# Ten late tiles instead of eight in a mixture-of-experts kernel, and table constants made earlier

## The edit

`LATE` goes from 8 to 10, which makes `bulk` 31. `COMBINE` places the 18 combinations in the second to fifth late tile (4, 5, 5, 4) in place of the second to sixth (2, 4, 5, 4, 3). The eleven VectorE instructions that make the table constants move from behind the last dense group to a place ahead of the first. GpSimd scatters the last group ahead of the last four weight chunks of the set it is splitting, not behind them. The scratch space for the late tiles' gate indices is another part of memory. One more thing follows from `LATE`: `ZEROED` becomes 19.

```diff
--- before.py
+++ after.py
@@ -54,14 +54,14 @@
 ROWS = NE * CAP + P
 MINT = 2 * TOK // P
 YT = MINT + NE
-LATE = 8
+LATE = 10
 ZERO_ROW = YT * P
 ZEROED = YT - MINT + LATE + 1
 XW = DM + 4
 MAXT = 48
 RING_Y = 12
 BACK = 4
-COMBINE = (0, 2, 4, 5, 4, 3, 0, 0)
+COMBINE = (0, 4, 5, 5, 4, 0, 0, 0, 0, 0)
 assert sum(COMBINE) == NTILE and len(COMBINE) == LATE
 RING = 3
 
@@ -503,9 +503,9 @@
                     split_chunk(3, c - 4)
                 if c == 9:
                     scatter(GROUPS - 2)
+            scatter(GROUPS - 1)
             for c in range(CPW - 4, CPW):
                 split_chunk(3, c)
-            scatter(GROUPS - 1)
             for n in range(4, SETS):
                 for c in range(CPW):
                     split_chunk(n, c)
@@ -925,10 +925,6 @@
             dve.wait_ge(s_yzero, 16 * (ZEROED + 1))
             dve.wait_ge(s_const, 13)
             dve.tensor_copy(zeros[:, DM:XW].bitcast(I32), tok[:, NTILE:NTILE + 1].to_broadcast([P, XW - DM])).then_inc(s_zero, 1)
-            group(0, False)
-            with dve.Fori(1, GROUPS) as g:
-                group(g, True)
-
             n = [0]
 
             def step(ins):
@@ -945,6 +941,10 @@
             step(dve.tensor_scalar(shift, iota_e[:, :], float(CAP), None, ALU.mult))
             step(dve.tensor_tensor(t_tri[:, :, :], iota_e[:, :, None].to_broadcast([P, NE, NE]),
                                    iota_e[:, None, :].to_broadcast([P, NE, NE]), ALU.is_ge))
+
+            group(0, False)
+            with dve.Fori(1, GROUPS) as g:
+                group(g, True)
 
             mark_tokens(GROUPS - 1)
             for j in range(GT):
@@ -1025,8 +1025,9 @@
                .then_inc(s_table, 1)
             split_xs(1)
 
-            late_t, late_f = t_tri[:, 1, 0:LATE], t_tri[:, 2, 0:LATE]
-            past_end = t_b[:, 0:LATE, :]
+            scratch = t_a[:, :, :].rearrange("p a b -> p (a b)")
+            past_end = scratch[:, 0:LATE * NE].rearrange("p (i e) -> p i e", e=NE)
+            late_t, late_f = scratch[:, 96:96 + LATE], scratch[:, 112:112 + LATE]
             step(dve.tensor_scalar(late_t, t_i18[:, 0:LATE], ends[:, NE - 1:NE], float(-LATE), ALU.add, ALU.add))
             step(dve.tensor_tensor(past_end, late_t[:, :, None].to_broadcast([P, LATE, NE]),
                                    ends[:, None, :].to_broadcast([P, LATE, NE]), ALU.is_ge))
```

## What the kernel has to compute

```python
def reference(q, k, v, w_in, w_out, w_gate, w_noise, noise, w1, w2):
    scores = where(block_mask, scale * q @ k.T, -1e9)
    x = softmax(scores) @ v                      # 4 x 8 heads -> (2304, 512)
    h = x @ w_in                                 # (512, 2048)
    x = softplus(h) @ w_out                      # (2048, 512)
    noisy = x @ w_gate + log1p(exp(x @ w_noise)) * noise
    top2, w = two largest of noisy per token, softmax over them
    out = zeros_like(x)
    for e in range(8):
        for k in range(2):
            mask = top2[:, k] == e
            h = maximum(x[mask] @ w1[e], 0)      # (512, 1024)
            out[mask] += w[mask, k, None] * (h @ w2[e])   # (1024, 512)
    return out
```

## Where the time went without the edit

| What | Value |
|---|---|
| median of 3 runs | 1272.39 us (1272.14 to 1272.61) |
| the profiled execution | 1270.73 us, span 1268.6 us |
| TensorE (PE) busy | 1181.6 us, 93% |
| VectorE (DVE) busy | 503.5 us, 40% |
| ScalarE (ACT) busy | 450.9 us, 36% |
| GpSimd (POOL) busy | 494.1 us, 39% |
| issue of the 36 gathers | 1147.06 to 1191.48, about one in 1.25 us |
| table constants on VectorE | 683.27 to 690.98 |
| first copy `x2T` of the last group, VectorE | 692.20 |
| last group's row numbers written | 706.62 |

### Its profile

The page is one execution under the profiler, slowest core; times in us unless marked ns, Lnnn a source line. Parts: engine busy times, 40 slices in busy tenths (PEclk is TensorE's granted clock), DMA queues, the critical chain, the costliest instruction groups (busy, mean ns, idle before and its releaser), DMA issues.

```text
span 1268.6 us, 21334 instructions
## 1 busy us (share of the span) xinstructions
PE 1181.6 (93%) x6587; PEld 1039.0 (82%) x6588; DVE 503.5 (40%) x1102; ACT 450.9 (36%) x820; POOL 494.1 (39%) x494
## 2 busy tenths in 40 slices
PE   5999999999999999999997289999999999999990
PEld 5999999889989999898986178888888888888870
DVE  6666666563444444544475331111111111112620
ACT  4555555433434353443432022222222222222220
POOL 7445555390010010101288379189993000006412
PEclk9999999999999999999998599999999999999995
DMA  6555444310010010101143454167411111116853
GB/s 156 164 163 146 124 129 111 122 56 1 1 51 1 8 42 0 50 0 50 52 148 115 134 166 177 41 223 258 173 49 41 41 41 41 50 41 209 281 138 53
DMA packets 84656, 122.05 MB, mean 96 GB/s; under 512 B 33408, under 2 KB 33408, under 8 KB 84608
## 3 DMA queue, kind: packets, MB, share of 16 engines
q1 hardware_dynamic: 65200, 78.09, 19.8%
q0 software_dynamic: 7168, 21.05, 5.8%
q10 hardware_dynamic: 12240, 22.30, 5.5%
HBM read 87.68 MB, written 33.72 MB: 96 GB/s over the span
## 4 chain that ended last, share of the span: by engine, by line
PE 89%; DMA 4%; DVE 3%; issue 1%; POOL 1%; ACT 1%; ACTq 0%; DVEq 0%; SPq 0%; POOLq 0%
PE ps L1120 7%; PE ps L1271 6%; PE ps L1273 6%; PE ps L1272 6%; PE ps L1297 5%; PE ps L1295 5%; PE ps L1296 5%; PE ps L1178 5%; PE ps L1180 5%; PE ps L1179 5%; PE ps L1194 5%; PE ps L1195 5%; PE ps L1193 5%; PE ps L1084 3%; DMA out<-y_back,late_tok 3%; PE ps L1281 3%
## 5 line engine op out<-in xcount | busy, mean ns | idle before, releaser
L469 POOL TENSOR_TENSOR W<-raw,W 128x512 fp32r<-128x512 f32 x160 | 207.5, 1297 | 13.3
L999 DVE TENSOR_TENSOR hT_lo<-ps,hT_hi 128x512 fp32r<-128x512 f32 x82 | 52.8, 686 | 280.2 <-ACT hT_hi L682 280.2
L487 POOL DMA_INDIRECT x_sorted<-x,rows_of x36 | 36.2, 1007 | 291.3 <-DVE rows_of L888 279.6
L467 POOL TENSOR_SCALAR W<-raw 128x512 fp32r<-128x512 f32 x160 | 102.9, 643 | 104.8 <-DMA raw<-w_all 103.5
L1271 PE MATMUL ps<-W,xs_hi 128*128 x328 | 132.8, 405 | 3.3 <-DVE xs_lo L993 3.3
L1178 PE MATMUL ps<-x_hi,W 128*128 128x384 f32 x384 | 133.1, 347 | 3.1 <-DVE g_sb L824 3.1
L824 DVE SCALAR_TENSOR_TENSOR g_sb<-ps,h_abs 128x384 f32<-128x384 f32 x96 | 53.6, 558 | 196.0 <-ACT h_abs L624 194.3
L620 ACT ACTIVATE h_abs<-ps 128x384 f32<-128x384 f32 x96 | 47.2, 492 | 234.0 <-PE ps L1180 222.1
L1295 PE MATMUL ps<-W,hT_hi 128*128 x328 | 128.4, 392 | 2.1 <-DVE hT_lo L999 2.1
L1180 PE MATMUL ps<-x_hi,W 128*128 128x384 f32 x384 | 130.4, 339 | 0.0
L1179 PE MATMUL ps<-x_lo,W 128*128 128x384 f32 x384 | 130.0, 339 | 0.0
(11 more groups left out here) (185 smaller groups left out, 2297.1 us busy)
## 6 DMA issues: line engine op xcount, KB each, us to landing
raw<-w_all SPq DMA_DIRECT2D x80, 512.0 KB, 6.3
xs<-x_sorted ACTq DMA_DIRECT2D x41, 256.0 KB, 2.7
y_packed<-y_sb ACTq DMA_DIRECT2D x40, 256.0 KB, 2.0
q_raw<-qT SPq DMA_DIRECT2D x64, 144.0 KB, 3.0
k_raw<-kT SPq DMA_DIRECT2D x64, 144.0 KB, 3.0
out<-y_high SPq DMA_DIRECT2D x18, 256.0 KB, 4.6
y_packed<-zeros SPq DMA_DIRECT2D x17, 256.0 KB, 3.0
v_sb<-v SPq DMA_DIRECT2D x32, 128.0 KB, 2.2
```

What stands on the lines that cost most here:

```text
L469: pool.tensor_tensor(W[:, buf, 1, at], raw[buf][c // 2][:, c % 2, :], hi.bitcast(FP32), ALU.subtract).then_inc(s_w, 1)
```

## Expected

TensorE is busy almost throughout, but the serial GpSimd adds behind it set the end. Gains of 21.3 us (tail) and 4.6 (router), less 1.2 (dense groups), sum to 24.7 us: 1247.7 us, range 1243.5 to 1254.

## Measured

Faster: a run takes 1.4% less time than it did.

| | before | after |
|---|---|---|
| median | 1272.50 us of 4 runs (1272.14 to 1273.26) | 1254.91 us of 4 runs (1253.08 to 1257.55) |
| profiled execution | 1270.73 us, span 1268.6 us | 1257.55 us, span 1255.8 us |

The ratio is 0.986, with a 95% interval of 0.9843 to 0.9877: the change takes off 17.6 us where 24.7 us were forecast, and the time lies 0.9 us above the stated range. The interval reaches from 1252.5 to 1256.9 us, so the bound of 1254 us lies inside it; the forecast of 1247.7 us does not.

What follows compares the result with a forecast made beforehand.

Steps and rivals of the forecast that it cites:

- the adds no longer queue behind TensorE: Tail: nine adds of 5.67 us after the first end at 1237.2, ahead of the last tile's output.
- the tenth is issued near 1240 us: Tail: the tenth add needs the last tile's output; the end follows 7.3 us later at 1247.3, 21.3 us less.
- about 21: Tail before the change: about 21 us were said to lie behind the last tile.
- the first add moves up by 35.5 us, to 1186.2: Late tiles: last combination in the fifth of ten late tiles moves three tiles of 12.2 us, minus a little, ahead.
- strongest rival: Late tiles: combinations wait for gathers, first add stays, two more adds cost 2 x 5.67 us: 1280 us; slower overall 0.02.
- 4.6 us go at the router: Router: constants held VectorE until 691.01 while the first transpose ended at 687.1; some 4.6 us go.
- about 1.2 us are added ahead of the dense groups: Before the dense groups: 7.7 us of constants meet 6.51 us of idle time, adding about 1.2 us.
- The sum of the constants' two terms: Router and dense groups: 4.6 us gained less 1.2 us added, the 3.4 us gained elsewhere than the tail.

## Afterwards

### Why the prediction was wrong, and what of it was right

The expert stage runs 41 tiles, each of 128 token rows through one expert, one after another; the late tiles are the last eight of them before and the last ten after. The main cause of the measured gain is the tail of the kernel, what runs behind the last tile. Before, the eight adds of the late tiles to the output ran one after another, 5.67 us each, and began only when all 18 token tiles were combined and stored; the last was issued 22.3 us after TensorE's last output was taken. With ten late tiles and the combinations done by the fifth, the adds run beside TensorE and the last is issued 2.3 us after that output. That is 20 us. With the late tiles alone changed, and the constants left behind the dense groups, the kernel took 1257.57 us against 1272.84 on the same chip, with a slowdown of the tiles of 5.7 us in it.

What failed is a term that the prediction put at nothing without a reason: it counted with tiles of 12.2 us, as before, and its sum has no term for a change of their pace. Three small buffers whose size follows the number of late tiles lie ahead of the buffers `hT_hi` and `hT_lo`, the stationary operands of the second expert multiplication, and moved them by 96 bytes. The multiplications then start 234 ns apart, not 227; a tile takes 12.42 us, not 12.245, and 41 tiles lose 7.1 us. From the forecast (1247.7 us) to the measurement (1254.9 us) there are 7.2 us; that the two agree so closely is partly luck, as other terms were off in both directions. Shown from both sides: the kernel before, with nothing but these two buffers (and scratch space idle in this stage) moved to the changed kernel's addresses, took 1279.17 us against 1272.84; the changed kernel, with 416 unused bytes ahead of them, took 1244.6 us against 1271.9 of the kernel before on its chip, with tiles of 12.22 us. Between the changed kernel without and with these bytes lie 10.3 us by the medians, and 7.8 us by their ratios to the kernel before (0.986 and 0.9799); 41 tiles times 0.20 us are 8.2. The two were not timed side by side, so the difference is not assigned.

Point by point:

- That the adds no longer queue behind TensorE, and that the tenth is issued near 1240 us: right in mechanism, 1.4 us short. The forecast put the last add 0.9 us behind the take of the last output, and it was 2.3 us. The ninth late tile is what holds it. The last tile has no next tile's first multiplications in it, so its output comes 10.4 us after the ninth's and not 12.2; the ninth's store, reload and add take 12.2 us from its take at 1235.98 to the landing of its add at 1248.18, and only then can the tenth be issued. Before the change there were 29.5 us, not "about 21", from that take to the end of the span; 21 us is what of them could go.
- That the first add moves up by 35.5 us, to 1186.2: it came at 1192.45. The tile under way then was later by 6.6 us (VectorE's split of its hidden values at 1190.47, before at 1183.88), so against the tiles the forecast was right. VectorE never waited for a gather: its combinations run back to back in each tile, and the gathers were 1.25 us apart as before. The prediction's strongest rival, combinations stalled by gathers, did not come.
- That 4.6 us go at the router: too small. The rows that it was read from give 3.9 us (from 687.1 to 691.01). From the last split of the dense groups to the row numbers there were 23.9 to 24.0 us in the three kernels that make the constants behind the dense groups and 16.7 to 18.3 in the five that make them ahead, 5.6 to 7.2 us less. In the profiled execution of the changed kernel it is 5.7 us. The first copy of the last group came 4.4 us earlier against the end of the dense groups, close to the forecast. The other 1.3 us came right behind it: the second copy, which came 3.6 us after the first before the change, comes 2.3 us after it. TensorE's idle time ahead of the first routing multiplications went from 5.8 us to 0.8. Before, the granted clock had fallen to 0.50, the 1.2 GHz level, by 693 us, and these eight multiplications took 1.89 us; after, it was still 1.00 up to 696 us, and they took 1.06.
- That about 1.2 us are added ahead of the dense groups: not clear of the variation. In the changed kernel's profile it is 0.8 us. But from the last split of attention to the first softplus there were 7.8, 8.2 and 8.7 us in the three kernels with the constants behind the dense groups and 8.5 to 9.1 in the five with them ahead, so the means are 0.45 us apart and the ranges overlap. The constants took 7.4 us, most of them at 0.6 to 0.7 us each beside GpSimd's splits.
- The sum of the constants' two terms was 3.4 us; with the constants and the scatter moved alone the kernel was 7.1 us faster by the medians (4.3 to 8.9 us). So by the medians the forecast was too low by 3.7 us there, too high by 1.4 us at the tail, and silent on 7.1 us in the tiles. Together this is 4.8 of the 7.2 us; the rest is not assigned. With 416 unused bytes and tiles of 12.22 us the changed kernel takes 1244.6 us, 3.1 us below the forecast.

What stays open is why the address counts. All four kernels whose `hT_hi` starts 160 bytes over a multiple of 256, as `W` does, have the fast tile, and all four that start 0 or 32 over it have a slow one. That the remainder of 128 counts is ruled out, as 219936 has the same one as 219808. Whether it is the operand's own remainder or its remainder against the moving operand's was not tried, nor which of the two buffers does it. A second, smaller effect shows between kernels with `hT` alike: tiles of 12.42 and 12.447 us at 219904, and of 12.22 and 12.245 at 160 over a multiple of 256. These 0.025 us or so lie in the 12 multiplications behind the transposes, 2.83 us in the kernels with ten late tiles and 2.85 in those with eight. `h_sb`, which the transposes read, starts 96 bytes further on in the former; that this is the cause was not tried.

### What to carry to other kernels

When a change alters the size of any buffer, compare the addresses of the matmul operands behind it, and look at the pace of TensorE's instructions in a stage that the change does not touch: 7 ns in each of 984 multiplications cost 7 us where the whole change gained 17.6, and unused bytes won them back. A chain of dependent DMAs behind the last tile is worth starting earlier, up to the point where its last link but one, with its store and reload, sets the end. Work that is moved out of a wait into idle time also shortens what stands behind the wait, here a part of TensorE's stretch at the lower clock, so the gain can be more than the work's own length.

### What the runs showed of the hardware

- The start of two stationary fp32r operands (512 bytes of each partition in one multiplication) changes the pace of full 128 x 128 by 128 x 512 multiplications: 226.7 ns apart at 219808, 220064 and 220320, 232.9 at 219936, 233.9 at 219904. The weight loads last 188 ns in the record in either case, so the loss does not show in their rows. The slow pace reaches past these multiplications: at 219904 the next five, with another stationary operand at an unchanged address, start 229 to 236 ns apart and the ones behind them 227.
- Eight-element operations of VectorE took 0.6 to 0.7 us each beside GpSimd's weight splits, and about 0.2 us once these had stopped. One pair of five-element operations held in this way in attention (1.28 and 1.40 us) left TensorE idle for 1.79 us, after which the granted clock was 0.50 from 31 to 37 us; that execution was 4.2 us later from there on.
